# Order of the copies of accumulated products in the first feed-forward stage of a fused attention and two-MoE kernel

## What was changed

`m_out1` (and, in tile 1, `y_out1`) goes ahead of `raw_high1` on ScalarE, `m_back1` ahead of `seven_sums1` of pair 1 on VectorE, `x_high` of the next tile from pair 1 to pair 2, and the pairs whose second square VectorE makes, not ScalarE, are 3 and 5 where they were 1 and 3.

```diff
-DVE_SQUARES = (1, 3)
+DVE_SQUARES = (3, 5)
@@ ScalarE, seven_pair(t, p, buf)
                 if p not in DVE_SQUARES:
                     act.activation(bank[(2 * p + 1) % BANKS][:, :], act_out[:, 1, :], ACT.Square).then_inc(second_squared, 1)
-                raw_high1(s, n, slot)
                 if p == 1 and known(t, 2):
                     y_out1()
                 elif p == 1:
                     m_out1(t - 1)
+                raw_high1(s, n, slot)
                 if p == 5:
                     row_copy(t - 1)
                 if p == 6:
                     root(t - 1)
                 sums_high1(s, n, slot)
-                if p == 1:
+                if p == 2:
                     x_high(TILE, t + 1, 1 - buf)
@@ VectorE, tile1(t)
                 for p in range(PAIRS1):
-                    seven_sums1(t, p)
                     if p == 1 and not known(t, 2):
                         m_back1(t - 1)
+                    seven_sums1(t, p)
```

## The program it belongs to

```python
# x: attention output, 6016 tokens x 256, float32
# stage 1: w_in 256x2048, w_out 2048x256
h = np.maximum(x @ w_in, 0.0)
x = h * h @ w_out
# stage 2: w_gate, w_val 256x1536, w_out2 1536x256
rms = np.sqrt(np.mean(x * x, axis=-1, keepdims=True) + 1e-6)
xn = x / rms * rms_g
g = xn @ w_gate
out = (g / (1 + np.exp(-g)) * (xn @ w_val)) @ w_out2
```

## Where the time went without the edit

| what | before |
|---|---|
| median of 3 runs | 1136.11 us |
| the profiled execution, its span | 1133.9 us, 1132.1 us |
| TensorE busy | 1123.4 us (99%) |
| VectorE busy | 847.4 us (75%) |
| ScalarE busy | 698.8 us (62%) |
| GpSimd busy | 335.4 us (30%) |
| granted TensorE clock | 1.0 over the span |
| stretch 405 to 448 us, of 43.00: TensorE, VectorE, ScalarE busy | 43.00, 37.42, 36.90 us |
| in the chain, starts of the first up product of four successive pairs | 405.21, 410.47, 415.73, 421.22 us |
| copy of three products by VectorE (L976) | 11 times, 0.947 us each, 144.8 to 570.4 us |
| copy of four products by ScalarE (L652) | 11 times, 1.027 us each; waited 3.8 us in 6 of them for TensorE |

### Profiler output for the unedited kernel

The page is one execution under the profiler, slowest core; times in us unless marked ns, Lnnn a source line. Parts: engine busy times, 40 slices in busy tenths (PEclk is TensorE's granted clock), DMA queues, the critical chain, the costliest instruction groups (busy, mean ns, idle before and its releaser), DMA issues.

```text
span 1132.1 us, 18835 instructions
## 1 busy us (share of the span) xinstructions
PE 1123.4 (99%) x6510; PEld 1003.1 (89%) x6510; DVE 847.4 (75%) x1372; ACT 698.8 (62%) x1116; POOL 335.4 (30%) x289
## 2 busy tenths in 40 slices
PE   9999999999999999999999999999999999999998
PEld 8899888988999889999888888888888888888898
DVE  6887888888888888888866666666667676676753
ACT  6776888788888788888745444343444444444433
POOL 0041474574343343343362010102101021010120
PEclk9999999999999999999999999999999999999999
DMA  9610111121110110111120100000000000100000
GB/s 364 253 48 1 33 55 56 30 66 57 29 38 29 30 37 28 28 38 29 29 103 29 56 19 20 19 19 20 33 21 19 19 19 19 37 19 14 19 11 24
DMA packets 26451, 51.45 MB, mean 45 GB/s; under 512 B 5496, under 2 KB 7696, under 8 KB 26000
## 3 DMA queue, kind: packets, MB, share of 16 engines
q1 hardware_dynamic: 25808, 50.09, 13.2%
q10 hardware_dynamic: 576, 0.52, 0.1%
HBM read 38.23 MB, written 12.37 MB: 45 GB/s over the span
## 4 chain that ended last, share of the span: by engine, by line
PE 78%; DVE 10%; ACT 7%; issue 4%; DMA 1%; ACTq 0%; DVEq 0%; SPq 0%; POOL 0%; POOLq 0%
PE bank L1121 16%; PE bank L1122 16%; PE bank L1123 16%; PE y_psum L1264 8%; PE y_psum L1266 8%; PE y_psum L1265 8%; PE bank L1128 2%; DVE right_lo L1013 2%; ACT right_hi L622 2%; DVE right_sum L966 1%; PE y_psum L1121 1%; PE y_psum L1123 1%; PE y_psum L1122 1%; DVE right_sum L964 1%; DVE right_sum L962 1%
## 5 line engine op out<-in xcount | busy, mean ns | idle before, releaser
L1013 DVE TENSOR_TENSOR right_lo<-right_sum,right_hi 128x1024 fp32r<-128x1024 f32 x148 | 198.9, 1344 | 50.4 <-ACT right_hi L622 26.8
L1097 DVE TENSOR_TENSOR right_raw<-bank,act_out 128x512 f32<-128x512 f32 x120 | 82.8, 691 | 126.8 <-PE bank L1123 124.6
L1264 PE MATMUL y_psum<-right_hi,left_hi 128*128 128x256 f32 x592 | 167.9, 284 | 4.2 <-DVE m_copy L976 4.2
L1265 PE MATMUL y_psum<-right_lo,left_hi 128*128 128x256 f32 x592 | 167.5, 283 | 0.0
L1266 PE MATMUL y_psum<-right_hi,left_lo 128*128 128x256 f32 x592 | 167.5, 283 | 0.0
L1121 PE MATMUL bank<-x_hi,w_hi 128*128 128x512 f32 (+1 forms) x384 | 148.8, 388 | 0.0
L1122 PE MATMUL bank<-x_lo,w_hi 128*128 128x512 f32 (+1 forms) x384 | 148.7, 387 | 0.0
L1123 PE MATMUL bank<-x_hi,w_lo 128*128 128x512 f32 (+1 forms) x384 | 147.7, 385 | 0.0
L800 ACT ACTIVATE act_out<-bank 128x512 f32<-128x512 f32 x120 | 71.3, 595 | 119.2 <-PE bank L1123 119.2
L426 POOL TENSOR_TENSOR x_lo<-x_raw,x_hi 128x512 fp32r<-128x512 f32 (+1 forms) x48 | 63.3, 1340 | 247.5 <-ACT x_hi L579 246.3
L622 ACT ACTIVATE right_hi<-right_sum 128x1024 fp32r<-128x1024 f32 x88 | 93.4, 1061 | 53.6 <-DVE right_sum L966 52.1
(11 more groups left out here) (165 smaller groups left out, 2625.4 us busy)
## 6 DMA issues: line engine op xcount, KB each, us to landing
x_raw<-vT SPq DMA_DIRECT2D x11, 512.0 KB, 3.7
normalised_x<-y SPq DMA_DIRECT2D x11, 512.0 KB, 2.7
x_raw<-normalised_x SPq DMA_DIRECT2D x11, 512.0 KB, 3.7
outT<-y SPq DMA_DIRECT2D x11, 512.0 KB, 2.7
qk_raw<-q SPq DMA_DIRECT2D x9, 512.0 KB, 9.0
qk_raw<-k SPq DMA_DIRECT2D x9, 512.0 KB, 10.3
rinv<-norm_row SPq DMA_DIRECT2D x11, 256.0 KB, 4.3
win_raw<-w_in SPq DMA_DIRECT2D x4, 512.0 KB, 11.3
```

Of the source, the lines that this page charges most:

```text
L1013: dve.tensor_tensor(right_lo[:, slot, RAW:, :], right_sum[:, slot, :, :], f32(right_hi[:, slot, RAW:, :]), ALU.subtract).then_inc(hidden_l ...
L1097: dve.tensor_tensor(raw, halves(bank[2 * k + 1][:, :]), halves(act_out[:, k, :]), ALU.mult).then_inc(hidden_done, 1)
L1264: pe.matmul(out, left[0], right[0], start=start, stop=False, skip_group_check=True)
L1265: pe.matmul(out, left[0], right[1], start=False, stop=False, skip_group_check=True)
```

## On the chip

The edit cost 1.5% of the run time.

The changed kernel takes 1152.9 us (median of 4 runs, 1151.43 to 1153.28) against 1135.95 us before (4 runs). The ratio is 1.015, with a 95% interval of 1.0137 to 1.0162: slower by 17 us. The profiled span grew by 19.1 us, from 1132.1 to 1151.2.

The account below looks back on a forecast made before the run. TensorE was taken to bound stage 1, stopped at tile boundaries: 1136.1 us, less 4.2 us of waits for VectorE's copy, plus 1.1 us of new stalls, gave 1133.0 us, range 1131.0 to 1136.3.

Parts of the forecast that it names:

- The removal of the old waits: At stage 1 tile boundaries, TensorE's waits for VectorE's copy of the last tile's products go in full: 4.2 us less.
- The delay of pair 1: Pair 1's sums wait for old products plus 0.95 us copy, but lose a 0.7 us square; bank room, no cost.
- The delay of pair 3: ScalarE's 1.04 us rounding of x just ahead of pair 3 stalls 0.1 us a tile, 1.1 us over 11 tiles.
- Squares of VectorE in pair 5: Pair 5's square lands behind weight pieces on VectorE in tiles 2 to 4; priced at nothing, but with risk.
- The way to the other side: Pair 3 waits 0.4 us in 11 tiles, pair 5's square 0.7 us in three: 1138.4 us; over 0.2% slower: chance 0.08.

## Looking back

### Why the prediction was wrong

**The main cause.** VectorE's copy of the last tile's products, put ahead of pair 1's sums, makes those sums late. TensorE then waits for the banks of its up products, which VectorE frees with the low parts of the pair two before. With VectorE's copy moved alone the kernel took 1147.38 us against 1136.09 us: 11.3 us, where the whole change lost 17 us. With ScalarE's copy moved alone it took 1137.33 us. The copy cannot begin before the old products are complete, and everything behind it in VectorE's queue stands with it. In a steady tile of the run with VectorE's copy moved alone, VectorE idled 1.34 us for TensorE and began pair 1's first square 1.08 us after the end of the old products, where the kernel before began it 1.46 us ahead of that end. The delay of 2.5 us runs on through pairs 2 and 3 (2.6 us at pair 3's low part) and uses up the 1.86 us by which that low part used to be early. Then TensorE waits for the bank.

The Trainium skill, in "PSUM — Partial Sum Buffer", section "Engine vs sequencer instructions", says that the queues of ScalarE, VectorE and GpSimd are strict FIFO. By that rule a copy that waits holds back sums whose inputs are ready. The trace of that run agrees: 1.34 us of idle time with pair 1's relus done.

**The delay is carried from tile to tile.** In the steady tile of the whole change VectorE's copy did not idle. VectorE came to it late: it had lost 1.96 us of its lead at pair 0 already (2.57 us against 4.53 us before). The lead is the time by which a pair's low part is ready ahead of TensorE. Before, VectorE lost 2.67 us of it from pair 0 to pair 3 and won at least that back in pairs 4 to 7 and the next pair 0, so a lead of 1.86 us was left at the tightest place. With VectorE's copy moved alone it lost 4.03 us, and from a lead of nothing at pair 3 it won back 3.2 us; the tile grew by 0.87 us (43.17 us against 42.30 us). With the whole change it lost 3.83 us and won back 2.5 us; the tile grew by 1.48 us. The copy has a second releaser as well: in three of the eleven tiles of the whole change it stood some 1.25 us each for GpSimd, which still had to multiply an earlier result by the reciprocal root. In none of the eleven did it idle for TensorE.

**The removal of the old waits: right.** The prediction took away 4.2 us of TensorE's waits for VectorE's copy. In the profile after none of the five is left. A new wait of 1.2 us for ScalarE's copy stands at one boundary, in the tile that begins the second pass of the loop, and one of 0.6 us for VectorE's last copy where stage 2 begins.

**The delay of pair 1: the step that failed.** The prediction said that the sums would wait for the old products plus 0.95 us of copy, less a square of 0.7 us, and put this delay at nothing: "I find room in the banks". At pairs 1 and 2 there was room (a lead of 1.40 and 1.16 us in the steady tile of the whole change), but the delay did not end there; it reached pair 3, and the next tile. The boundary that it had read (the one at 398.95 us, the tile that begins the loop's second pass) is one where VectorE was late already: its first square began there at 398.80, only 0.15 us ahead of the old products' end. In the steady tiles it began 1.27 to 2.11 us ahead. So the wait that the old order hid was much longer than read, and 2.9 us of start time were lost in the changed kernel's steady tile (from 1.46 us ahead to 1.46 us behind).

**The delay of pair 3: right in place, wrong in the sum.** The prediction named this very wait: x's rounding just ahead of pair 3, whose second square waits for ScalarE, and the bank behind it. It priced it at 0.1 us a tile, from a delay near 1.0 us against a slack of 0.8 us. With x's rounding moved alone pair 3 lost 1.08 us, so that delay was sized well, and no wait for the bank showed in steady tiles. The slack was not: at the boundary that it read, the timeline has TensorE at the bank at 415.56 us, or 414.73 us without the old delay, 0.5 us after 414.20; in the steady tile it was 1.86 us. The larger miss is that both delays act on the same pair and had to be added: 2.2 us were already there at pair 2 (the last of its right sums began 6.38 us after the old products' end before and 8.61 us after the change), and x's rounding made them 3.1 us at pair 3. Less 1.86 us of slack that is 1.26 us; TensorE's idle time there is 1.16 us. The steady tile is longer by 1.48 us. The waits for the bank, put at 1.1 us over 11 tiles, came to 16.2 us.

**Squares of VectorE in pair 5: half right.** They were priced at nothing, with a risk in the early tiles. Second waits did appear there, 0.66, 0.70 and 0.69 us in tiles 2, 3 and 4. Yet with x's rounding left in pair 1 and both copies moved, the squares' shift took the time from 1148.87 to 1144.78 us. With x's rounding moved as well it changed nothing clear (1152.38 us without it, 1152.9 us with it).

**The way to the other side: right in its places, too small.** The slower case was put at 1138.4 us, with 0.4 us a tile at pair 3 and 0.7 us in three tiles at pair 5. Both waits came, the second at its size; the one at pair 3 was 1.16 to 1.37 us in tiles 6 to 11, three times that, and up to 2.15 us in tiles with weight pieces.

**The share of each part.** Moved alone, the two copies cost 12.9 us (1148.87 us) and x's rounding 5.4 us (1141.33 us). On top of copies and squares the rounding cost 8.1 us. These do not add up simply, since a delay costs only beyond the slack that others leave. No run has the whole change with VectorE's copy alone put back, so what that copy costs in the company of the other moves is not measured. Of what x's rounding alone costs, 1.3 us in the profiled run came with a granted clock of 0.50 for 3 us, after TensorE had stood 2.10 us; why its waits for VectorE's copy grew stays open.

### What to carry to other kernels

An instruction moved ahead in an in-order queue brings its own wait with it: before moving it, compare the moment its releaser finishes with the moment the engine now starts the work that will stand behind it, in several tiles and not only at the boundary that shows the wait. Ask for a second releaser too. Delays on one engine chain are added first and compared with the slack once, and what the engine cannot win back within a tile is carried into the next. A wait seen in 5 of 11 tiles can be dearer to remove than to keep, if the cure acts in all 11.

### What the runs showed that was not expected

A wait costs more than the idle time listed for it. In the steady tile after, the idle time before the late L1121 is 1.16 us, but the tile is 1.48 us longer. Part of the difference is in the late matmul, 0.50 us instead of 0.40 us, and part in the modelled end of the last one before it. TensorE's busy time rose by 4.7 us on the same 6510 matmuls, which fits this, though it was not added up wait by wait. Starts of the same instruction from tile to tile measure a loss better than the sum of idle times.

With VectorE's copy moved alone, pair 1's low rounding on VectorE (L1013) began 5.14 us after the old products' end in the steady tile (3.05 us before), and so met another part of GpSimd's combining. It took 2.32 us, with GpSimd's L489 running from 456.96 to 458.25; before it took 1.21 us for the same pair. Pair 2's took 1.89 us before and 1.23 us then, so the meeting moved more than it grew: L1013's mean over the span is 1344 ns before and 1349 ns after the full change. The Trainium skill, in "SBUF — State Buffer", section "Who interferes with whom", says that a VectorE instruction with two SBUF inputs contends with a GpSimd instruction that reads SBUF, and that the port pair they share is "an exclusive lock". The rows agree: L1013 was 1.1 us longer, and GpSimd's instruction had 1.24 us to run when it began.
